# Attention, gated feed-forward and routed experts on one core: one scaling instruction per attention step, the first rounding inside the attention, routing matmuls amid a chunk, fewer routing instructions, and a list read by another queue

**Profiler page.** One profiled execution on the slowest core, in us unless ns is written; L12 is line 12 of the kernel. 1 busy time (PEld: TensorE's weight loads), 2 busy tenths in 40 slices (PEclk: granted clock), 3 DMA queues, 4 the chain that ended last, 5 costly groups with the idle time before them and its releaser, 6 DMA issues.

```text
span 876.1 us, 12144 instructions
## 1 busy us (share of the span) xinstructions
PE 804.5 (92%) x4330; PEld 655.3 (75%) x4330; DVE 411.0 (47%) x753; ACT 362.0 (41%) x666; POOL 293.7 (34%) x507
## 2 busy tenths in 40 slices
PE   5778887799999999999999986999999999999993
PEld 4667775588787878778788765888888888888882
DVE  6667878455443433433325472254526253644221
ACT  5667876443324312333114442254425344544221
POOL 6989996100000030000410243333433334333330
PEclk9999998899999999999999898999999999999998
DMA  9596531143001000010013435155626354645211
GB/s 178 162 264 139 130 71 31 52 144 96 1 1 49 0 1 1 1 48 1 16 47 96 157 102 134 37 169 139 183 46 189 63 158 132 186 110 124 41 35 19
DMA packets 77893, 77.81 MB, mean 89 GB/s; under 512 B 45870, under 2 KB 54718, under 8 KB 77840
## 3 DMA queue, kind: packets, MB, share of 16 engines
q1 hardware_dynamic: 70384, 64.16, 25.4%
q0 software_dynamic: 7456, 12.98, 8.3%
HBM read 60.22 MB, written 14.28 MB: 85 GB/s over the span
## 4 chain that ended last, share of the span: by engine, by line
PE 74%; POOL 9%; issue 6%; DVE 4%; DMA 2%; SPq 2%; ACT 1%; POOLq 0%; DVEq 0%; ACTq 0%
PE banks L462 24%; PE banks L949 15%; PE banks L484 10%; PE banks L914 8%; PE banks L927 8%; POOL prob L1316 4%; PE banks L904 1%; PE banks L923 1%; PE banks L943 1%; PE banks L1407 1%; POOL W L1306 1%; PE banks L1442 1%; POOL slots L364 1%; PE banks L1420 1%; PE banks L502 1%
## 5 line engine op out<-in xcount | busy, mean ns | idle before, releaser
L462 PE MATMUL banks<-XN,W 128*128 128x512 f32 x840 | 208.2, 402 | 8.6 <-ACT XN L550 5.2
L462 PEld LDWEIGHTS banks<-XN,W 128*128 128x128 f32 x840 | 160.0, 192 | 49.1 <-issue 7.0
L949 PE MATMUL banks<-W,XN 128*128 128x512 f32 x646 | 171.5, 400 | 0.9 <-DVE XN L1020 0.9
L949 PEld LDWEIGHTS banks<-W,XN 128*128 128x128 f32 x646 | 117.1, 188 | 24.1 <-DVE XN L1020 1.3
L364 POOL DMA_INDIRECT slots<-entry,slot_x x24 | 25.9, 1080 | 277.8 <-DVE slot_x L759 271.4
L1020 DVE TENSOR_TENSOR XN<-banks,XN 128x512 fp32r<-128x512 f32 x56 | 38.7, 692 | 123.2 <-ACT XN L983 123.2
L674 DVE TENSOR_TENSOR act_b<-act_b,banks 128x512 f32<-128x512 f32 x36 | 24.8, 688 | 143.7 <-ACT act_b L557 143.7
L927 PE MATMUL banks<-W,W_end 128*128 128x512 f32 x336 | 89.0, 400 | 0.0
L1316 POOL TENSOR_SCALAR prob<-prob,rinv 128x256 f32<-128x256 f32 (+1 forms) x96 | 83.2, 884 | 15.4 <-DVE rinv L1604 15.2
L914 PE MATMUL banks<-W,W_end 128*128 128x512 f32 x336 | 85.1, 404 | 2.7 <-DVE W_end L1008 2.7
L648 DVE TENSOR_TENSOR W<-stage,W 128x1024 fp32r<-128x1024 f32 x60 | 73.1, 1224 | 29.2 <-ACT W L642 28.4
(11 more groups left out here) (186 smaller groups left out, 1065.4 us busy)
## 6 DMA issues: line engine op xcount, KB each, us to landing
stage<-in_moe_w_dram SPq DMA_DIRECT2D x64, 512.0 KB, 3.6
W<-W SPq DMA_DIRECT2D x8, 480.0 KB, 4.0
rawq<-in_q_dram SPq DMA_DIRECT2D x16, 192.0 KB, 3.5
rawk<-in_k_dram SPq DMA_DIRECT2D x16, 192.0 KB, 4.1
rawv<-in_v_dram SPq DMA_DIRECT2D x16, 192.0 KB, 4.2
out_dram<-xT SPq DMA_DIRECT2D x1, 3072.0 KB, 11.7
moe_rows<-xT SPq DMA_DIRECT2D x12, 256.0 KB, 2.6
stage<-in_moe_w_gate_dram SPq DMA_DIRECT2D x4, 512.0 KB, 4.2
```

The lines of the kernel that those rows point to most:

```text
L462: last = nc.tensor.matmul(bank[b0 + n % 2][:], up_weight(kind, hw, k, c), xn[:, hx, k, :], start=(m == 0 and k == 0), stop=(m == 2 and k = ...
L949: last = nc.tensor.matmul(bank[5][:], he[:, hh, k, :], w2_part(e, hw, k), start=(q == 1), stop=(q == 24))
```

**Old kernel.**

- runs (3): 879.28 to 880.44 us, median 880.08
- profiled execution: 877.89 us, its span 876.1
- mean granted TensorE clock: 0.968
- TensorE busy: 804.5 us (92%)
- VectorE: 411.0 (47%)
- ScalarE: 362.0 (41%)
- GpSimd: 293.7 (34%)
- DMA: 77.8 MB in 77,893 packets

**Computes.**

```python
scores = q @ k.T / sqrt(64)           # 2 batches, 8 heads, 768 positions, head size 64
keep   = (pos_k < 8) | (0 <= pos_q - pos_k < 96)
scores = scores - slope[h] * dist     # dist: the distance, 96 for the far global keys
a = softmax(where(keep, scores, -1e9)); attn = a @ v
x = attn.reshape(1536, 512)
xn = x / sqrt(mean(x * x) + 1e-6) * rms_g
x = (silu(xn @ w_gate) * (xn @ w_val)) @ w_out          # 512 -> 1536 -> 512
noisy = x @ w_router + log1p(exp(x @ w_noise)) * noise  # 8 experts
top2 = the two largest; weights = softmax over the two
out[n] = sum over the two of weight * relu(x[n] @ w1[e]) @ w2[e]   # 512 -> 1024 -> 512
```

**Change tried.**

1. `normalize` is one `tensor_tensor` over both heads, with the reciprocals as a broadcast second input. The waits for the two first bias rows go from GpSimd.
2. `far_bias` moves from GpSimd to ScalarE, to steps 0 and 2 of a pair, after `expo`.
3. `RMS` is 36 for 37; the row scalings stand at RMS+6 (one), RMS+7 (two) and RMS+8 (one).
4. `norm_high(0, ·)` and `norm_low(0, ·)` are done in the attention's last step and right after it, on waits of their own.
5. `up` signals `gg` after its gate half; the sigmoid and the first product start from it, the second product waits for `gv`.
6. `rms(g+1)` stands between the two halves of `up(g, 9)`, `positions(g-1)` between those of `up(g, 4)`; the waits for their readers move to chunks 10 and 5, and banks 0 and 1 are exchanged.
7. Routing: one cast and one compare over both choices, one copy of the tokens (in `logits`, where it waits for the earlier scatters) and one of the gates, one product, one reduction, the last copy merged with its arithmetic, the base copy behind the rank's reader; the order of the logits' copy and of the first exponential is exchanged.
8. Last group's routing: `gate_exp` before the first relu of tile 0, the rank matmuls between the fourth and fifth matmul of the second half of the first product, `entries` and `slots` before the first low part of tile 0; the first weight piece's low part after it.
9. The list is read by SP, behind piece 6 of expert 1; GpSimd reads its registers before it waits for the list.

```diff
@@ names
-            return bank[0 if g < NG - 1 else 7]
+            return bank[1 if g < NG - 1 else 7]
-            return bank[7 if g == 0 else 1]
+            return bank[7 if g == 0 else 0]
@@ sp_moe
+                    if e == 1 and j == NP2 - 2:
+                        sp.wait_ge(sems["sc"], 16 * 2 * NT)
+                        sp.wait_ge(sems["xm"], 16 * NT)
+                        sp.dma_start(lst.rearrange("p n w -> p (n w)"),
+                                     slots_d.rearrange("(p n) w -> p (n w)", p=P)).then_inc(sems["slots"], 16)
@@ pe_moe
-                if c == 9 and g + 1 < NG:
+                if c == 10 and g + 1 < NG:
                     pe.wait_ge(sems["va"], g + 2)
-                if c == 4 and g >= 1:
+                if c == 5 and g >= 1:
                     pe.wait_ge(sems["posr"], g)
...
-                    if kind == 0 and between is not None:
-                        between()
+                    if kind == 0:
+                        last.then_inc(sems["gg"], 1)
+                        if between is not None:
+                            between()
...
+            def next_rms(g):
+                pe.wait_ge(sems["h"], g * FC + 9)
+                rms(pe, g + 1)
...
+                        if c == 3 and g >= 1:
+                            up(g, c + 1, between=lambda: positions(g - 1))
+                        elif c == 8 and g + 1 < NG:
+                            up(g, c + 1, between=lambda: next_rms(g))
-                    if c == 2 and g >= 1:
-                        positions(g - 1)
-                    if c == 7 and g + 1 < NG:
-                        rms(pe, g + 1)
@@ act_moe, dve_moe
-                act.wait_ge(sems["gv"], n + 1)
+                act.wait_ge(sems["gg"], n + 1)
...
                 link(nc.vector.tensor_tensor(a, a, bank[n % 2][:], ALU.mult))
+                dve.wait_ge(sems["gv"], n + 1)
                 nc.vector.tensor_tensor(a, a, bank[2 + n % 2][:], ALU.mult).then_inc(sems["h"], 1)
...
-            act.wait_ge(sems["att"], 1)
-            norm_high(0, 0)
-            norm_high(0, 1)
...
-                for c in range(2):
-                    link(nc.vector.tensor_copy(topf[:, c, :], topi[:, :, c]))
-                    link(nc.vector.tensor_tensor(pick[:, c], eidx[:], ...
+                link(nc.vector.tensor_copy(topf[:], topi[:, :, 0:2].rearrange("p t c -> p c t")))
+                link(nc.vector.tensor_tensor(pick[:], eidx[:].unsqueeze(1).to_broadcast([P, 2, GT, E]), ...
...
-                for c in range(2):
-                    link(nc.vector.tensor_tensor(pick[:, c], pick[:, c], spos[:], ALU.mult))
-                    link(nc.vector.reduce_sum(slot[:, c, :], pick[:, c], AX.X))
+                link(nc.vector.tensor_tensor(pick[:], pick[:], spos[:].unsqueeze(1).to_broadcast([P, 2, GT, E]), ALU.mult))
+                link(nc.vector.reduce_sum(slot[:], pick[:], AX.X))
@@ pool_experts
-            pool.wait_ge(sems["xm"], 16 * NT)
-            nc.gpsimd.dma_start(lst.rearrange("p n w -> p (n w)"), slots_d.rearrange("(p n) w -> p (n w)", p=P))\
-                .then_inc(sems["slots"], 16)
             pool.wait_ge(sems["cnt"], 1)
-            pool.wait_ge(sems["slots"], 16)
             for e in range(E):
                 n, first = tiles_of(pool, e)
+                if e == 0:
+                    pool.wait_ge(sems["xm"], 16 * NT)
+                    pool.wait_ge(sems["slots"], 16)
@@ attention
-        RMS = UB - 11
+        RMS = UB - 12
...
-                for side in range(2):
-                    p = prob[:, w % 3, side, c:CW]
-                    last = nc.gpsimd.tensor_scalar(p, p, rinv[:, w % 4, side:side + 1], None, ALU.mult)
-                last.then_inc(s_norm, 1)
+                p = prob[:, w % 3, :, c:CW]
+                nc.gpsimd.tensor_tensor(p, p, rinv[:, w % 4].unsqueeze(2).to_broadcast([P, 2, CW - c]), ALU.mult)\
+                    .then_inc(s_norm, 1)
...
+                nc.scalar.activation(bias[:, h], dist, ACT.Copy, scale=-(2.0 ** (-8.0 * (h + 1) / H))).then_inc(s_bias, 1)
...
+                    if m + 1 < HP and i in (0, 2):
+                        far_bias(2 * (m + 1) + i // 2)
...
+                    if w == UB - 1:
+                        act.wait_ge(s_prepT, ROUNDS * PAIRS)
+                        act.wait_ge(s_vL, 2 * PAIRS)
+                        norm_high(act, 0, 0)
                 high(UB - 1)
+                norm_high(act, 0, 1)
...
+                    if w == UB - 1:
+                        dve.wait_ge(s_probT, UB - 2)
+                        norm_low(dve, 0, 0)
                 low(UB - 1)
+                dve.wait_ge(s_probT, UB)
+                norm_low(dve, 0, 1)
```

127 lines of the change are left out of this document (69 added, 58 removed).

**Estimate beforehand.** GpSimd was taken to bound the attention for long stretches; 15.0 + 2.0 + 2.0 + 6.7 + 5.5 = 31.2 us off the profiled 877.89 gave 846.7, and 2.2 more for the median 849, range 842 to 861.

**After the run.** New time over old: 0.9715, so faster.

The changed kernel takes 854.51 us (median of 4 runs, 853.70 to 855.25) where the kernel before, beside it, took 879.68 (878.40 to 880.44): a ratio of 0.9715, with a 95% interval of 0.9698 to 0.9732. The forecast was 849.0 within 842 to 861, faster: sign and range held, the gain was 24.2 us in the profiled executions (853.70 against 877.89) and not 31.2.

The account below looks back on a forecast made before the run.

Parts of the forecast that it names:

- One scaling per step: GpSimd's attention scaling: one merged broadcast instruction takes 1.28 us (1.1 to 1.83) for the two's 1.83.
- Rival (b): Attention scaling: the broadcast instruction costs as much as the two, 1.8 us; gain 20, time 860; chance 0.12.
- rival (c): Attention scaling, steps 12 to 47: not streamed and held by VectorE, 2.7 us; slower, 886; chance 0.04.
- To step 36: Attention up to step 36: 15.0 us gained (11 to 17), with pairs at 14.4 us for 17.3.
- the sum of SP's queue: Attention loads: SP's list starts about 4.1 us earlier, so step 12 starts at 47.5 and step 18 at 64.0.
- rival (a): Attention: another bound, the scaling's round trip or VectorE, paces the pair at 15.7 us; time 855; chance 0.18.
- Last two pairs: Attention steps 36 to 47: about four normalisations in the chain, 0.55 us each; 2.0 gained (0 to 5).
- all stay: Steps 36 to 47: sum of squares, two table loads with their functions and four Newton instructions remain, lengthening the stretch.
- First group rounded inside: Boundary from attention to feed-forward: 2.0 us gained (0.5 to 3.5), with last values delayed by 0.75.
- Means and ranks, sigmoid: Feed-forward: TensorE's small stands at means, ranks and group ends shrink; 6.7 us gained (5 to 8).
- Routing and list: Routing up to the third expert tile: last slot_x 3.7 us earlier, list read earlier; 5.5 gained (3 to 7).
- the 0.7 booked for it: Third expert tile: half the excess of 12 matmuls taking 4.55 us against 3.02 is regained, 0.7 us.

Follow-up runs that it names:

- two runs, one in each direction: Merged scaling alone in the kernel before: 869.72 us; the changed kernel with two scalings a step again: 865.38 us.
- the control: The changed kernel with only bounds added to the register loads of the experts' tile counts: 853.33 us, ratio 0.9677 to the kernel before.

**Why the prediction was right or wrong.**

*One scaling per step: right in direction, cheaper than its bounds.* 1.04 us for an estimate of 1.28 between 1.1 and 1.83; just below the lower end. Rival (b) (1.8), and rival (c) with it (2.7, slower from 2.5 on), fell with this row. The Trainium skill, "GPSIMD Engine Reference", section 3.1, gives two-input `tensor_tensor` 2.6 cycles an element. For plain second inputs the runs agree: 2.36 us for 1,024 columns and 1.28 for 512 in the kernel with the sums on GpSimd, 2.1 ns a column between the two, near the 2.2 that 2.6 cycles make at the section's 1.2 GHz (an estimate). For the broadcast second input they don't: (1040 - 614) / 256 = 1.7 ns a column. The measurement decides, and the page's rule, which spoke against the change, does not apply to this form.

*To step 36: right, 13.7 for 15.0.* Step 12 began at 47.17 for 47.5 and step 18 at 64.06 for 64.0, with the short wait for rawk that the sum of SP's queue had given. A pair takes 14.8 and not 14.4; three pairs make the 1.2 us. It is a small part of rival (a): the scaling ran faster than assumed and the pair slower, so GpSimd, with 5 x 1.04 + 0.61 + 6.9 = 12.7 us of work a pair, is no longer what paces it. What does was not tested. Step 36 came between 108.5 and 111.2 in the traces of kernels with the same work ahead of it, a difference that is nearly all there at step 2; before and after are equal there, so the 13.7 is the change.

*Last two pairs: wrong, and the step that failed.* "About four normalisations lie in the chain, 0.55 each: 2.0 (0 to 5)" (four times 0.55 is 2.2) was written for a stretch that I had taken to be paced as the pairs ahead of it, with the mean added. It is -4.0. The scaling gave nothing (two runs, one in each direction), because with or without it the twelve steps wait for VectorE's and ScalarE's part of the mean. The trace after shows the step that costs most, ScalarE first, then VectorE:

```profile
128.90 1.28 ACT L417 ACT_TABLE_LOAD   x1
130.19 0.63 ACT L417 ACTIVATE early<-early 128x512 f32<-128x512 f32 x1
130.73 0.58 ACT L1514 ACTIVATE pT<-banks 128x512 fp32r<-128x512 f32 x1
```

```profile
131.34 0.69 DVE L1630 TENSOR_TENSOR pT<-banks,pT 128x512 fp32r<-128x512 f32 x1 [3.26 <-ACT pT L1514]
131.95 0.68 DVE L424 TENSOR_TENSOR early<-early 128x512 f32<-128x512 f32 x1
...
134.58 0.75 DVE L437 SCALAR_TENSOR_TENSOR xT<-xT,gain,early 128x512 f32<-128x512 f32 x1
135.25 0.68 DVE L1618 TENSOR_REDUCE nmax<-banks 128x2 f32<-128x512 f32 x1
```

VectorE stands 3.26 us for a rounding queued behind table load and function, then does 3.3 us of mean work, the first row scaling last, and only then the maximum that the next exponential waits for. GpSimd sees it as 7.08 us without a scaling:

```profile
136.28 1.04 POOL L1326 TENSOR_TENSOR prob<-prob,rinv 128x512 f32<-128x512 f32 x1 [7.08 <-DVE rinv L1625]
```

Of the loss, 1.4 is the rounding inside, which I had booked at 0.75, and partly as idle time used, under the next heading; 1.7 is a second fall of the granted clock, which two of the four traces with this attention work have; 0.9 is the bunching of the row scalings, which the prediction had as a small gain that the rounding gives back. In this stretch, "all stay" was true of the instructions and no reason for a gain. So the term failed in its step "about four normalisations lie in the chain": none did, and the three costs beside it were put at nothing here.

*First group rounded inside: the mechanism right, the price of the delay off.* The stand is 2.84 us for 5.22; 2.6 us are gained behind and 1.4 lost ahead, where 0.75 was booked: 1.2 net for a forecast of 2.0, inside its range of 0.5 to 3.5.

*Means and ranks, sigmoid: right, 6.2 for 6.7.* Six stands of 5.6 us in all have gone or shrunk to 0.3. The granted clock took a little back: 0.94 from 240 to 300 us, with TensorE busy 59.72 of 60 there (0.97 before).

*Routing and list: right in size, 6.2 for 5.5, partly by other terms.* The last slot_x ends the chain at 489.17, 7.5 us behind the start of the first expert product for 12.1 before: 4.6 earlier for 3.7. The read by SP is worth 0.3 to 0.5. Another 0.9 came where nothing was forecast, in the issue of the eight scatters: from the first to the last 9.7 us (489.61 to 499.35) and not 10.6 (512.50 to 523.13, in GpSimd's order of time). The slow clock after the stand stayed: the 12 matmuls at 515.43 take 4.61, so the 0.7 booked for it did not come, though the stand fell from 5.91 to 2.52.

*The sum.* 24.2 for 31.2: the 7 missing are 6.0 in the last two pairs and 1.3 ahead of step 36; the others nearly cancel. The range had to hold a stretch in which the forecast gain turns into a loss, and did so by rival (a)'s width, not by its mechanism; that much of its holding is luck.

**What to carry to other kernels.**

An engine's busy share of one stage says nothing of the next, even where the loop is the same: where extra work (here a mean) rides in some of the steps, cost those steps on their own, by asking which engine's queue that work sits in, and what waits behind it. Work put into an engine's idle time at a stage's end is not free either, because it is ahead of the last step's own operations in the queue; price the delay and the gain as two terms. Work moved to an idle engine has to be back before the consumer's queue reaches it: VectorE lost here by waiting for GpSimd what it had saved in work. And before two traces are compared at one point, compare them at an early point that the change can't reach: here traces of the same work stand up to 2.4 us apart at step 2.

**What the runs showed of the hardware that was not expected.**

GpSimd, groups by form, in the kernel with the sums of squares on it (out<-in, count, busy us, mean ns):

```profile
L1338 POOL TENSOR_TENSOR prob<-prob,rinv 128x512 f32<-128x512 f32 x40 | 41.6, 1040 | 38.1 <-DVE rinv L1643 38.1
...
L397 POOL TENSOR_TENSOR early<-early 128x1024 f32<-128x1024 f32 x1 | 2.4, 2362 | 0.2 <-ACT early L389 0.2
L401 POOL TENSOR_TENSOR early<-early 128x512 f32<-128x512 f32 x1 | 1.3, 1277 | 0.0
...
L433 POOL TENSOR_TENSOR early<-early 128x512 f32<-128x512 f32 x1 | 1.0, 1040 | 0.0
L439 POOL TENSOR_SCALAR early<-early 128x512 f32<-128x512 f32 x1 | 0.6, 616 | 0.0
```

At 512 columns an operation of two different tensors takes 1277 ns; with a broadcast second input, and also with the same tensor as both inputs (line 433 squares one), 1040; with two immediates 616. Immediates alone don't make it cheap, though: the bias row, one input times one immediate, rounded to fp32r on writing, took 1811 for 640 columns; which of its differences costs that was not tested. The one-input form with a per-partition scalar took 937 for 256 columns, so of the two ways to scale these rows on GpSimd that were run, the kernel had used the slower.

In the last twelve steps of the attention the granted clock fell to 0.5 in every trace with the whole mean: once before and in the control, twice in the execution profiled after the change. The four traces with the changed attention have one fall (38.6 and 38.7 us) or two (39.9 and 40.3); those with one agree to 0.1 us, and a second costs 1.3 to 1.7. A longer fall at the same place cost nothing here (mean clock 0.87 for 0.91, 38.7 for 38.6 us). With the mean made small the clock stayed at 1.00 through the same twelve steps.
